# Attention, MLP and normalised MLP in one kernel: the attention's engine queues ordered over two score tiles, six probability buffers, and four of five turned blocks copied by ScalarE

## The diff under test

- TensorE: in even slots the weighing stands first, then the scores, the turning of tile m - 4 and a q/k unit; in odd slots the scores stand first and the weighing second. The units stand in slots 0 to 6 of a pair, the weighing pieces in slots 0 to 3 and 5 to 7.
- VectorE: the mask of an even tile and of the odd one behind it both stand in the odd slot; the sums with epsilon and the reciprocals are done once for two tiles, in the even slot; the copy of turned blocks comes one slot later and has one block of five instead of two.
- ScalarE: the copy of turned blocks has four blocks instead of three, and stands last; in even slots the exponential stands first.
- GpSimd: the normalisation waits for reciprocals of two tiles, and the threshold runs three tiles ahead instead of two.
- The probabilities have six buffers instead of three, where a gap was.

```diff
     UNITS = 7
-    UNIT_AT = {0: 0, 1: 1, 2: 2, 4: 3, 6: 4, 7: 5, 8: 6}
-
-    WEIGH_AT = {3: (0, 0, 0, 2), 4: (1, 0, 2, 4), 5: (2, 0, 4, 5), 8: (0, 1, 0, 2), 0: (1, 1, 2, 4), 1: (2, 1, 4, 5)}
+    UNIT_AT = {0: 0, 1: 1, 2: 2, 3: 3, 4: 4, 5: 5, 6: 6}
+
+    WEIGH_AT = {0: (0, 0, 1), 1: (0, 1, 3), 2: (0, 3, 4), 3: (0, 4, 5),
+                5: (1, 0, 2), 6: (1, 2, 3), 7: (1, 3, 5)}
+    GROUP_END = (3, 8)
+    COPY_X_AT = {4: 0, 8: 1}
+    TURN_LAG = 4
+    NORM_LAG = 3
+    PR = 6
+    BLOCKS_A = 4
 
...
         k_t = place(att, "k_t", [P, 2, 2, S], F32R)
         v_raw = place(att, "v_raw", [P, 2, 2, NB, D])
         x_sb = place(att, "x_sb", [P, 2, WIDE])
-        place(att, "gap_p", [P, 1600])
-        probs = place(att, "probs", [P, 3, PW])
+        probs = place(att, "probs", [P, PR, PW])
         p_t = [place(att, "p_t0", [P, 2, NB, 2 * P]), place(att, "p_t1", [P, 2, NB, WIDE])]
         row_max = place(att, "row_max", [P, BODY])
         thresh = place(att, "thresh", [P, BODY])
...
 
             def normalise(d, m):
                 c = m % BODY
-                need(pool, inverted, BODY, d, m + 1)
+                need(pool, inverted, TILES, d, m // 2 + 1)
                 settle()
-                pool.tensor_scalar(probs[:, m % 3, 0:S], probs[:, m % 3, 0:S], row_inv[:, c:c + 1], 1.0,
+                pool.tensor_scalar(probs[:, m % PR, 0:S], probs[:, m % PR, 0:S], row_inv[:, c:c + 1], 1.0,
                                    ALU.mult, ALU.mult).then_inc(normed, 1)
 
             def w1_piece(i):
...
                         m = TILES * e + j - BODY
                         if tile_lives(d, m):
                             normalise(d, m)
-                            if tile_lives(d, m + 2):
-                                threshold(d, m + 2)
+                            if tile_lives(d, m + NORM_LAG):
+                                threshold(d, m + NORM_LAG)
                         if not isinstance(d, int) or d < BODIES1:
                             if j < 2:
...
                         else:
                             if m + BODY in W1_SLOTS:
                                 w1_piece(W1_SLOTS.index(m + BODY))
-                        if isinstance(d, int) and d == 0 and e == 1 and j in (3, 5):
+                        if isinstance(d, int) and d == 0 and e == 1 and j in (3, 5, 7):
                             threshold(0, (j - 3) // 2)
 
             pool.wait_ge(tau_made, 2)
...
                 return rows_ps[:, m % 2, :, 0:HS]
 
             def prob(m):
...
-                return probs[:, m % 3, 0:S].rearrange("p (a n) -> p a n", a=2)
+                return probs[:, m % PR, 0:S].rearrange("p (a n) -> p a n", a=2)
 
             def maximum(d, m):
                 c = m % BODY
...
                                          accum_out=row_sum[:, c:c + 1]).then_inc(masked, 1)
 
             def sum_eps(d, m):
+
                 c = m % BODY
-                need(dve, masked, BODY, d, m + 1)
-                dve.tensor_scalar(row_sum_eps[:, c:c + 1], row_sum[:, c:c + 1], 1e-9, None, ALU.add)\
+                need(dve, masked, BODY, d, m + 2)
+                dve.tensor_scalar(row_sum_eps[:, c:c + 2], row_sum[:, c:c + 2], 1e-9, None, ALU.add)\
                     .then_inc(eps_added, 1)
 
             def invert(d, m):
                 c = m % BODY
-                need(dve, eps_added, BODY, d, m + 1)
-                dve.reciprocal(row_inv[:, c:c + 1], row_sum_eps[:, c:c + 1]).then_inc(inverted, 1)
+                need(dve, eps_added, TILES, d, m // 2 + 1)
+                dve.reciprocal(row_inv[:, c:c + 2], row_sum_eps[:, c:c + 2]).then_inc(inverted, 1)
 
             def copy_b(d, m):
                 need(dve, x_summed, 2 * GROUPS, d, summed_before(m))
                 need(dve, turned, 2 * BODY, d, 2 * m + 2)
-                dve.tensor_copy(p_at(m, 3, NB), turned_as(m, turn_b, 2)).then_inc(b_copied, 1)
+                dve.tensor_copy(p_at(m, BLOCKS_A, NB), turned_as(m, turn_b, NB - BLOCKS_A)).then_inc(b_copied, 1)
 
             def slot(d, m):
                 if tile_lives(d, m):
                     maximum(d, m)
-                if tile_lives(d, m - 1):
-                    mask(d, m - 1)
-                    sum_eps(d, m - 1)
-                if tile_lives(d, m - 3):
-                    copy_b(d, m - 3)
-                if tile_lives(d, m - 1):
-                    invert(d, m - 1)
+                if m % 2 == 0:
+                    if tile_lives(d, m - 2):
+                        sum_eps(d, m - 2)
+                    if tile_lives(d, m - TURN_LAG):
+                        copy_b(d, m - TURN_LAG)
+                    if tile_lives(d, m - 2):
+                        invert(d, m - 2)
+                else:
+                    if tile_lives(d, m - 1):
+                        mask(d, m - 1)
+                    if tile_lives(d, m - TURN_LAG):
+                        copy_b(d, m - TURN_LAG)
+                    if tile_lives(d, m):
+                        mask(d, m)
 
             def body(d):
                 for m in range(BODY):
                     slot(d, m)
 
             bodies(dve, BODIES1, body)
-            for m in range(3):
+            for m in range(TURN_LAG):
                 slot(BODIES1, m)
-                for t in ((), (0, 1), (2, 3))[m]:
+                for t in ((), (0, 1), (2, 3), ())[m]:
                     dve.wait_ge(x0_hi, t + 1)
                     dve.tensor_tensor(x_l[:, 0, t, :], x_raw[:, t, :], x_h[:, 0, t, :].bitcast(F32),
                                       ALU.subtract).then_inc(x0_lo, 1)
...
                 act.sem_inc(x_stored[r], 16)
+            act.sem_inc(x_copied, 1)
             act.wait_ge(ident_made, 2)
             act.activation(powers[:, :], halves[:, :], ACT.Copy, scale=-1.0).then_inc(powers_made, 1)
...
             def copy_a(d, m):
                 need(act, x_summed, 2 * GROUPS, d, summed_before(m))
                 need(act, turned, 2 * BODY, d, 2 * m + 1)
-                act.activation(p_at(m, 0, 3), turned_as(m, turn_a, 3), ACT.Copy).then_inc(a_copied, 1)
+                act.activation(p_at(m, 0, BLOCKS_A), turned_as(m, turn_a, BLOCKS_A), ACT.Copy).then_inc(a_copied, 1)
 
             def copy_qk(d, e, i):
                 u, bank = unit_of(d, e, i)
 
                 need(act, qk_turned, 2 * UNITS, d, UNITS * e + i + 1)
 
...
-                need(act, scored, BODY, d, TILES * (e - 1))
+                if i == 0:
+                    need(act, scored, BODY, d, TILES * (e - 1))
                 main = bank[:, 0:FULL * P]
                 h, part = u // 3, u % 3
                 if u < 6 and part < 2:
                     at = P * h
-                    ins = act.activation(q_t[:, e, part, h, at:at + FULL * P], main, ACT.Copy, scale=q_scale[:, :])
+                    ins = act.activation(q_t[:, e % 2, part, h, at:at + FULL * P], main, ACT.Copy, scale=q_scale[:, :])
                 elif u < 6:
-                    ins = act.activation(k_t[:, e, h, 0:FULL * P], main, ACT.Copy)
+                    ins = act.activation(k_t[:, e % 2, h, 0:FULL * P], main, ACT.Copy)
...
-                need(act, turned, 2 * BODY, d, 2 * (m - 2))
-                act.activation(probs[:, m % 3, 0:S].rearrange("p (a n) -> p a n", a=2), rows_ps[:, m % 2, :, 0:HS],
+                need(act, turned, 2 * BODY, d, 2 * (m - PR + 1))
+                act.activation(probs[:, m % PR, 0:S].rearrange("p (a n) -> p a n", a=2), rows_ps[:, m % 2, :, 0:HS],
                                ACT.Exp, bias=row_max[:, c:c + 1]).then_inc(exped, 1)
 
...
 
             def store_x(d, m):
                 g, n = GROUP_OF[m % TILES], GROUPS * (m // TILES)
-                need(act, x_copied, 2 * GROUPS, d, n + g + 1)
+                need(act, x_copied, 2 * GROUPS, d, n + g + 2)
                 at = 2 * P * g
                 act.dma_start(x_dram[d * 2 + m // TILES, :, at:at + width(g)], x_sb[:, g, 0:width(g)])\
                     .then_inc(x_stored[g], 16)
 
             def slot(d, m):
-                late = (m - SUM_LAG) % TILES
-                done = m - SUM_LAG - 3 if late in (6, 2) else None
-                if late in (7, 3) and tile_lives(d, m - SUM_LAG - 4):
-                    store_x(d, m - SUM_LAG - 4)
-                if tile_lives(d, m - 4):
-                    copy_a(d, m - 4)
-                unit = UNIT_AT.get(m % TILES - 1)
-                if lives(d, 0, 1, BODIES1) and unit is not None and unit < 6:
-                    copy_qk(d, m // TILES + 1, unit)
-                if tile_lives(d, m - 1):
-                    exponential(d, m - 1)
-                if done is not None and tile_lives(d, done):
-                    copy_x(d, done)
-                unit = UNIT_AT.get(m % TILES)
-                if lives(d, 0, 1, BODIES1) and unit is not None and unit == 6:
-                    copy_qk(d, m // TILES + 1, unit)
+                here = m % TILES
+                e = (m - 1) // TILES + 1
+
+                def store_sums():
```

(91 more changed lines are left out.)

## What the kernel has to compute

```python
scores = scale * np.matmul(q, k.transpose(0, 1, 3, 2))       # 4 x 8 heads, 576 x 576
thresh = np.max(scores, axis=-1, keepdims=True) - tau
scores = np.where(scores >= thresh, scores, -1000000000.0)
attn = np.exp(scores - np.max(scores, axis=-1, keepdims=True))
attn = attn / (np.sum(attn, axis=-1, keepdims=True) + 1e-09)
x = np.matmul(attn, v)                                       # -> 2304 x 512
# first MLP: h = x @ w_in; g = (h >= 1 ? h : h <= -1 ? 0 : (h + 1)^2 / 4); x2 = g @ w_out
# second:    h = x2 @ w2_in; solu = h * softmax(h); layer norm over 1024; times g_ln; @ w2_out
```

## Where the time went without the edit

| what | us |
|---|---|
| three executions, median (lowest to highest) | 1052.93 (1052.38 to 1053.7) |
| the profiled execution's own time | 1054.79 |
| its span in the trace | 1053.0 |
| busy: TensorE matmul, VectorE, ScalarE, GpSimd | 985.4, 554.7, 440.1, 500.4 |
| TensorE busy in 440 to 470 us, behind the attention | 30.00 of 30.00 |

### One profiled run, no edit

One profiled execution on the slowest core, in us unless ns is written; L12 is line 12 of the kernel. 1 busy time (PEld: TensorE's weight loads), 2 busy tenths in 40 slices (PEclk: granted clock), 3 DMA queues, 4 the chain that ended last, 5 costly groups with the idle time before them and its releaser, 6 DMA issues.

```text
span 1053.0 us, 20323 instructions
## 1 busy us (share of the span) xinstructions
PE 985.4 (94%) x6560; PEld 846.5 (80%) x6560; DVE 554.7 (53%) x1325; ACT 440.1 (42%) x885; POOL 500.4 (48%) x774
## 2 busy tenths in 40 slices
PE   4889999889899877999999999999999999999998
PEld 3766666666666655899999999999999988888886
DVE  4777777777777758453332333233334454434443
ACT  3555655655656547343232323232333432322222
POOL 4566666656565568584333333332337333233330
PEclk9799999999999989999999999999999999999999
DMA  3021211222121223100000000001002321111101
GB/s 90 29 66 46 65 45 65 57 77 75 51 65 45 92 63 124 34 24 24 23 24 23 24 23 22 22 22 52 22 4 88 101 63 40 50 40 47 43 30 31
DMA packets 54103, 50.85 MB, mean 48 GB/s; under 512 B 12848, under 2 KB 45616, under 8 KB 54064
## 3 DMA queue, kind: packets, MB, share of 16 engines
q1 hardware_dynamic: 42608, 36.19, 11.9%
q10 hardware_dynamic: 11456, 14.16, 3.8%
HBM read 36.18 MB, written 14.16 MB: 48 GB/s over the span
## 4 chain that ended last, share of the span: by engine, by line
PE 84%; ACT 6%; issue 4%; DVE 3%; ACTq 1%; DMA 1%; POOL 0%; SPq 0%; POOLq 0%
PE rows_ps L1110 19%; PE rows_ps L1166 9%; PE bank_d L1067 9%; PE rows_ps L1083 8%; PE turn_a L1130 5%; PE turn_b L1130 5%; PE bank_d L1130 5%; PE bank_c L1130 5%; PE bank_d L1188 5%; PE bank_c L1188 5%; PE bank_c L1036 3%; PE turn_a L1048 3%; DVE probs L639 3%; ACT probs L827 3%; PE turn_b L1052 1%
## 5 line engine op out<-in xcount | busy, mean ns | idle before, releaser
L420 POOL TENSOR_TENSOR act_l<-gate,act_h 128x288 fp32r<-128x288 f32 x128 | 103.2, 806 | 228.4 <-ACT act_h L902 228.4
L695 DVE TENSOR_TENSOR gate<-rows_ps,half_relu 128x288 f32<-128x288 f32 x128 | 58.6, 458 | 266.5 <-ACT half_relu L898 266.5
L1083 PE MATMUL rows_ps<-k_t,q_t 128*128 128x288 f32 x640 | 125.3, 323 | 38.3 <-DVE probs L639 32.7
L453 POOL TENSOR_SCALAR probs<-probs,row_inv 128x576 f32<-128x576 f32 x144 | 107.3, 745 | 101.8 <-DVE row_inv L652 101.1
L1110 PE MATMUL rows_ps<-x_h,wi_h 128*128 128x288 f32 x512 | 152.1, 297 | 0.0
L1110 PE MATMUL rows_ps<-x_h,wi_l 128*128 128x288 f32 x512 | 151.5, 296 | 0.0
L1110 PE MATMUL rows_ps<-x_l,wi_h 128*128 128x288 f32 x512 | 150.9, 295 | 0.0
L1083 PEld LDWEIGHTS rows_ps<-k_t,q_t 128*128 128x128 f32 x640 | 92.3, 194 | 61.0 <-DVE probs L639 43.3
L633 DVE TENSOR_REDUCE row_max<-rows_ps 128x1 f32<-128x576 f32 x144 | 109.1, 757 | 42.8 <-PE rows_ps L1083 41.0
L797 ACT ACTIVATE p_t<-turn_a 128x384 f32<-128x384 f32 x144 | 71.0, 493 | 143.6 <-PE turn_a L1048 126.4
L639 DVE SCALAR_TENSOR_TENSOR probs<-rows_ps,thresh,probs 128x576 f32<-128x576 f32 x144 | 116.8, 811 | 14.8 <-ACT probs L827 9.5
(11 more groups left out here) (144 smaller groups left out, 2205.0 us busy)
## 6 DMA issues: line engine op xcount, KB each, us to landing
stage<-in_moe_w_in SPq DMA_DIRECT2D x24, 256.0 KB, 3.0
x_raw<-x_scratch SPq DMA_DIRECT2D x8, 576.0 KB, 4.0
x_scratch<-x_sb ACTq DMA_DIRECT2D x8, 576.0 KB, 3.1
q_raw<-in_q SPq DMA_DIRECT2D x16, 256.0 KB, 2.9
k_raw<-in_k SPq DMA_DIRECT2D x16, 256.0 KB, 3.4
v_raw<-in_v SPq DMA_DIRECT2D x16, 256.0 KB, 2.7
wo_raw<-in_moe_w_out SPq DMA_DIRECT2D x8, 512.0 KB, 4.3
y_raw<-x_scratch SPq DMA_DIRECT2D x16, 256.0 KB, 2.9
```

What stands on the lines that cost most here:

```text
L420: pool.tensor_tensor(dst, src, rounded.bitcast(F32), ALU.subtract).then_inc(done, 1)
L453: pool.tensor_scalar(probs[:, m % 3, 0:S], probs[:, m % 3, 0:S], row_inv[:, c:c + 1], 1.0, ALU.mult, ALU.mult).then_inc(normed, 1)
L1083: ins = pe.matmul(rows_ps[:, m % 2, a, 0:HS], q_t[:, e, o, head, cols], k_t[:, e, head, HS * a:HS * (a + 1)], start=(i == 0), stop=(i == l ...
```

## A guess before measuring

The prediction took waits between engines, with no engine full, to bound the attention. 0.22 x 144 = 32 us saved, less 3 us for start and end, gave 1053 - 29 = 1024 us, range 1004 to 1043 us.

## Timing with the edit

Run time went down by 3.2%.

The kernel with the change took 1018.63 us in the median (1018.11 to 1020.51, 4 runs), beside 1053.32 us for the kernel before: a ratio of 0.9675, with a 95% interval from 0.9658 to 0.9691, or 34.7 us less. The traces' spans are 1053.0 and 1016.3 us, 36.7 us apart; the profiled execution before took 1054.79 us, 1.5 us above that kernel's median, so the traces show the change a little larger than the medians do.

A forecast was written before the change was run, and what follows sets the result against it.

The forecast's parts named there:

- The four score matmuls of a tile wait for a mask: Middle of the attention: TensorE's scores wait for the mask of two tiles before, 8.8 us in the 100 us window.
- The mask is late because the exponential stands behind the copies: ScalarE's queue in attention: exponential behind a q/k copy and the copy of turned blocks, which waited 1.48 us for TensorE.
- What is left is a loop of two tiles near 5.0 us: Attention after the change: scores, weighing, turning, copy, exponential, mask and hand-overs, at most 2.5 us a tile.
- About 2.48 us a tile, 32 us saved: Middle of the attention: from 2.70 to about 2.48 us a tile, 0.22 x 144 = 32 us saved.
- Start and end gain less; I take off 3 us: Attention stage: its start and end gain less than its middle, so 3 us come off the saving.
- One turned block moves from VectorE to ScalarE: Copies of turned blocks in attention: one block moves to ScalarE; no size of its own was given.
- The units are spread, so that the last no longer meets the next scores: Attention: units in slots 0 to 6 keep the last off the next pair's first scores; no size given.
- The strongest way to end slower: Odd tile's mask and exponential behind turning, copy and another mask: 5.6 us for two tiles, 14 us more; slower 0.13.

## Afterwards

### Why the prediction was right on the time, and wrong on part of the mechanism

**The outcome and its main cause.** The forecast was 1024 us, in a range from 1004 to 1043 us, and 1018.6 us were measured, 34.7 us less than before. No engine was full in the attention of the kernel before; in many slots rings of waits through several engines held TensorE up. One ran from the scores of a tile over their maximum to the mask of the tile before and back to the scores, since there are two score buffers: 2.44 us for each tile in the tail of the kernel before. The other kept the exponential behind the copy of turned blocks in ScalarE's queue, and the mask behind the exponential. In the kernel before, the exponential put first (with six probability buffers) brought 10 us alone, two masks put together 0 us alone, and both together 23.5 us. These 23.5 of 34.7 us are the main cause: while one ring stands, most of what the other's removal could bring is lost.

**"The four score matmuls of a tile wait for a mask."** Right. This wait was 8.8 us in 200 to 300 us of the kernel before and 1.8 us after, and 32.7 and 11.2 us over the whole span.

**"The mask is late because the exponential stands behind the copies."** This step failed as a sole cause. With the exponential put first in the kernel before, and nothing else changed but the buffers, only 10 us were gained. A maximum of the next tile stands ahead of the mask in VectorE's queue and starts only behind that tile's scores; the chain of waits in the tail of the kernel before showed it, 401.15 - 398.71 = 2.44 us between scores with an exponential that was done in time. In the middle of the stage, from which the forecast argued, both causes lie on each other. The step was right in part, as putting the two masks together brought nothing while the exponential was late. The Trainium skill says in "Perfetto Trace Analysis", section "Tensor Engine Instruction (MATMUL, LD_WEIGHTS)", that ScalarE's and VectorE's queues are strictly first in, first out; the traces agree: in the kernel before the copy of turned blocks waited 1.48 us for TensorE until 208.71 us, and the exponential behind it started at 209.67 us, though its maximum had been done at 207.87 us.

**"What is left is a loop of two tiles near 5.0 us."** The forecast had scores, weighing, turning, copy, exponential and mask in line, and took its rate from this loop. The loop is there, and nearly of that size. The chain of waits of the kernel after, 211 to 217 us:

```profile
211.13 0.72 PE rows_ps L1115 x4
211.85 1.23 PE bank_d L1099 x8
213.08 0.60 PE turn_a L1079 x4
...
214.20 0.74 ACT probs L842
...
215.02 0.69 issue
...
215.84 0.80 PE rows_ps L1115 x4
```

From the odd scores at 211.06 us (by the timeline) to those two tiles on at 215.84 us are 4.78 us. But it does not set the rate: in the 100 us from 200 to 300 us TensorE waited for masks for only 1.8 us and was busy for 95.45 us. What sets the rate after the change is mostly TensorE's own work, 2.36 of 2.48 us a tile.

**"About 2.48 us a tile, 32 us saved."** The first number was met, 2.48 us, and that is partly luck, since it came from the loop and not from TensorE's work with the few waits that are left. What was mis-sized is the term before the change: 37 tiles in 100 us were read as 2.70 us a tile, and the copies of turned blocks stand 2.73 us apart. (2.73 - 2.48) x 144 = 36 us.

**"Start and end gain less; I take off 3 us."** Right in size for the attention, and made up for behind it. The copies of turned blocks, before and after, with their first and last start:

```profile
L797 ACT ACTIVATE p_t<-turn_a x144: 487/491/503, 26.6 to 421.3; 128x384 f32<-128x384 f32 x144
L811 ACT ACTIVATE p_t<-turn_a x144: 577/598/619, 28.2 to 387.5; 128x512 f32<-128x512 f32 x144
```

The first one came 1.6 us later. From there to the 19th the changed kernel gained 6.9 us, where the middle's gain of 0.25 us a tile makes 4.6; the granted clock was higher there too (0.91 instead of 0.83 in 20 to 60 us), and how much of the gain is due to that stays open. From the 127th to the last it gained 1.0 us, where the same rate makes 4.3. Together that is 2.6 us less than by the rate. The first matmul of the MLP then started 0.5 us behind the start of the last copy instead of 3.0 us (387.95 and 424.33 us), which gave 2.6 us back. What is missing at the end is about what TensorE's waits for normalised probabilities grew by, 4.0 us: four new ones of 0.4 to 1.3 us, and one of 5.5 us that had been 4.7 us. That one stands behind a load of the MLP's weights, for which GpSimd itself waited 5.3 us.

**A wait that the forecast did not have.** TensorE's wait for the q that GpSimd repeats grew by 8.3 us: seven times about 1.2 us, once in 18 tiles. In the chain of waits of the changed kernel a tile's scores end at 220.13 us, their maximum at 220.92 us, GpSimd's threshold follows the maximum, its repeated q follows the threshold in its queue, and TensorE's q/k unit starts at 221.85 us. GpSimd's threshold waited 30.9 us for maxima in 200 to 300 us, 7.3 us before. What it could bring to put the repeated q ahead was not tried.

**"One turned block moves from VectorE to ScalarE."** No part of the gain: the changed kernel with three blocks on ScalarE and two on VectorE took 1017.4 us.

**"The units are spread, so that the last no longer meets the next scores."** Right: on top of the two parts it brought about 5 us (1030.2 to 1025.1 us, on two chips), and the scores' wait for the last unit's copy fell from 4.9 us in 16 times to 0.9 us in one. The forecast gave it no price.

**What was left out.** TensorE's own order was not priced either. With the scores first in every slot the changed kernel took 1032.6 us, 14 us more, so the weighing ahead of the even scores is needed in it. The last 6.5 us, from 1025.1 to 1018.6 us (ratios 0.9730 and 0.9675), belong to this order, the turning behind the scores, the later copy and the joint sums; these were not told apart. Neither were the six buffers and the new order of ScalarE's queue.

**"The strongest way to end slower": 1067 us by a longer loop behind the turning.** It did not come. Two variants of the changed kernel show how near such losses are, by other paths. With the odd tile's mask put back behind the next maximum it took 1070.4 us, 51.8 us more: TensorE's weighing then stood in line with the ring of scores, maximum and mask, 5.32 us for two tiles. With ScalarE's copies put back ahead of the exponential it took 1404 us.

### What to carry to other kernels

Where no engine is full, write down every ring of waits (who needs whose buffer, and what stands ahead of it in each queue) and its time for one tile; a change to one ring is worth little (here 10 us and 0 us) while another of about the same length stands. Look for the rings in a stretch with less work, such as the tail, where a steady beat shows one alone. The parts of such a reordering can't be judged one by one: the pair of these two gave 23.5 us, and one part taken out of the whole cost 51.8 us, more than the 34.7 us that the whole had brought. And read the time of a tile from the spacing of one instruction for each tile over a long stretch; a count in a short window was 0.03 us off here, 4 us in 144 tiles.

### What was not expected

TensorE's busy time fell by 16.1 us (985.4 to 969.3 us) with the same 6560 matmuls. A score matmul alone shows the same length (317 ns before, 316 ns after, in 200 to 300 us), but four of them add 0.80 us behind a wait (chain of waits of the kernel before, at 225.28 us) and 0.53 us where they follow other work and start within it (kernel after, at 201.52 us). By the middle of the stage this makes some 11 of the 16.1 us, an estimate; the rest is put down to the clock, at whose lower level the trace before has some 25 us and the one after some 14 us; that share was not measured apart.

And in the kernel with the copies ahead of the exponential the granted clock was 0.80 over 100 to 200 us, a mean between the two levels of 1.2 and 2.4 GHz (0.5 and 1.0). TensorE had been busy for 5.01, 6.86 and 5.21 us in the three stretches of 10 us from 90 to 120 us, at 1.00; the clock was 0.83 in the next stretch and 0.50 in 140 to 150 us. Its waits for masks in 100 to 200 us came to 16.3 us, the longest 2.8 us. So a queue order that starves TensorE can cost twice.

```profile
100.00:200.00 100.00, 65.47 (x342) 43.49 (x343) 35.36 (x100) 32.46 (x60) 31.87 (x62) 0.80 0.10 31
```
